# Clustered attention and two MLP layers: the first head's operands by GpSimd, its low score passes first, zero products between

### Which function is being tuned?

```python
q_assign = np.argmax(np.einsum('bhsd,hcd->bhsc', q_n, c_n), axis=-1)
k_assign = np.argmax(np.einsum('bhsd,hcd->bhsc', k_n, c_n), axis=-1)
mask = q_assign[:, :, :, None] == k_assign[:, :, None, :]
scores = scale * np.matmul(q, k.transpose(0, 1, 3, 2))
scores = np.where(mask, scores, -1000000000.0)
...                                    # softmax over the last axis
out = np.matmul(attn, v)
...
h = x @ w_in                           # layer 1, 512 -> 2048
g = np.maximum(h, 0.0) + np.log1p(np.exp(-np.abs(h)))
y = g @ w_out
...
h = x @ w_in                           # layer 2
g = h * np.minimum(np.maximum(h + 3.0, 0.0), 6.0) / 6.0
return g @ w_out
```

### What does the change do?

For head 0, the high rows of q (into `qa` and `qb`) and of k (into `ka`) are copied by GpSimd instead of DMA, so that five DMAs are left, on their own counters (`first_moved`, and two on `parts_moved`). Similarities of head 1 move to the front of the `s_ps` banks and are reduced before head 0's one-hot rows are written; the found rows go to other PSUM banks and are written in two pieces. The first two score tiles do their `qb`/`kb` pass first, the `qa`/`ka` pass afterwards. Products of a zero tile (`keep_busy`) are issued after `find_first(1)` (14) and after the first three tiles of head 0 (6 each); the 8 after the first similarities are gone.

```diff
--- before.py
+++ after.py
@@ -161,6 +161,10 @@
         qk_scaled = sem("qk_scaled")
         qk_hi_ready = [sem(f"qk_hi_ready_slot{p}") for p in range(2)]
         qk_lo_ready = [sem(f"qk_lo_ready_slot{p}") for p in range(2)]
+        first_written = sem("first_written")
+        first_moved = sem("first_moved")
+        first_q = sem("first_q")
+        first_k = sem("first_k")
         parts_moved = [sem(f"parts_moved_slot{p}") for p in range(2)]
         sims = sem("sims")
         sim_step = sem("sim_step")
@@ -214,18 +218,22 @@
         block = ctx.enter_context(nc.Block())
 
         PART_DMAS = 10
-        FIRST_DMAS = 8
+        FIRST_DMAS = 2
         PAIRS = NH // 2
         N_CONSTS = 13
         TILES = NH * NT
 
         def sim_ps(n, h):
 
-            return pt_ps[0][:, h * SIMS:(h + 1) * SIMS] if n == 1 else s_ps[h][:, S:S + SIMS]
+            return s_ps[h][:, 0:SIMS] if n == 1 else s_ps[h][:, S:S + SIMS]
 
         def turned_ps(n):
 
             return o_ps[0:OH, 0:2 * P] if n < 2 else s_ps[1][0:OH, S:S + 2 * P]
+
+        def found_ps(r, c):
+
+            return ((pt_ps[2], o_ps), (pt_ps[1], pt_ps[0]))[r][c][0:CLUSTERS, 0:SPANS[c].stop - SPANS[c].start]
 
         def blocks(tile, u):
 
@@ -382,7 +390,9 @@
             load_qk(0)
             load_qk(1)
             load_v(0)
-            place_q(sp, 0)
+            sp.wait_ge(qk_lo_ready[0], 1)
+            sp.dma_start(kb[0:D, 0].bitcast(f32), qk_lo[D:P, 0].bitcast(f32)).then_inc(first_moved, 16)
+            sp.dma_start(qb[D:ROW_OH, 0].bitcast(f32), qk_lo[LOW1:D, 0].bitcast(f32)).then_inc(first_moved, 16)
             load_qk(2)
             place_q(sp, 1)
             place_k(sp, 1)
@@ -464,6 +474,8 @@
 
                 pool.wait_ge(qk_scaled, n - 1)
                 pool.wait_ge(parts_moved[n % 2], parts_done(n - 2))
+                if n == 2:
+                    pool.wait_ge(first_moved, 48)
                 pool.tensor_copy(qk_hi[:, n % 2], qk_raw[:, n % 2]).then_inc(qk_hi_ready[n % 2], 1)
 
             def qk_low(n):
@@ -527,6 +539,11 @@
             pool.wait_ge(consts, 12)
             pool.tensor_copy(first_bf[:, :], first[:, :, :].rearrange("p j c -> p (j c)")).then_inc(consts, 1)
             pool.wait_ge(consts, N_CONSTS)
+            pool.wait_ge(qk_hi_ready[0], 1)
+            pool.tensor_copy(qb[0:D, 0], qk_hi[0:D, 0].bitcast(f32)).then_inc(first_written, 1)
+            pool.tensor_copy(ka[0:D, 0], qk_hi[D:P, 0].bitcast(f32)).then_inc(first_written, 1)
+            pool.tensor_copy(qa[0:D, 0], qk_hi[0:D, 0].bitcast(f32)).then_inc(first_written, 1)
+            pool.wait_ge(first_written, 3)
             v_split(0)
             qk_scale(2)
             for n in range(NH):
@@ -622,13 +639,17 @@
 
             act.wait_ge(consts, 5)
             split_high(0)
-            place_k_high(act, 0)
+            act.wait_ge(qk_hi_ready[0], 1)
+            act.dma_start(kb[D:K_LOW, 0].bitcast(f32), qk_hi[D + LOW1:P, 0].bitcast(f32)).then_inc(first_moved, 16)
+            act.dma_start(ka[D:ROW_OH, 0].bitcast(f32), qk_hi[D:D + LOW1, 0].bitcast(f32)).then_inc(parts_moved[0], 16)
             split_high(1)
-            place_k_low(act, 0)
+            act.wait_ge(qk_lo_ready[0], 1)
+            act.dma_start(qa[D:ROW_OH, 0].bitcast(f32), qk_lo[0:LOW1, 0].bitcast(f32)).then_inc(parts_moved[0], 16)
             act.wait_ge(tops_tr, 1)
             act.activation(first_t[:, 0], pt_ps[2][0:CLUSTERS, :].bitcast(bf16)[:, 0:S], ACT.Copy).then_inc(tops_copied, 1)
             act.wait_ge(oh_found, 1)
-            act.activation(qa[ROW_OH:K_OH, 0], s_ps[0][0:CLUSTERS, 0:S], ACT.Relu, scale=MASK).then_inc(q_rows_ready, 1)
+            act.activation(qa[ROW_OH:K_OH, 0, SPANS[0]], found_ps(0, 0), ACT.Relu, scale=MASK).then_inc(first_q, 1)
+            act.activation(qa[ROW_OH:K_OH, 0, SPANS[1]], found_ps(0, 1), ACT.Relu, scale=MASK).then_inc(q_rows_ready, 1)
             tops_copy(1)
             exps(0)
             q_rows(1)
@@ -739,7 +760,7 @@
 
                 s = sim_ps(n, h).rearrange("p (j c) -> p j c", c=CLUSTERS)
                 best = sim_max[:, h * NT:(h + 1) * NT]
-                dve.wait_ge(sims, 2 * n + (2 if n == 1 else h + 1))
+                dve.wait_ge(sims, 2 * n + h + 1)
                 if n >= 2:
                     dve.wait_ge(scores, NT * (n - 2) + h + 3)
                 dve.tensor_reduce(best, s, X, ALU.max).then_inc(sim_step, 1)
@@ -796,10 +817,11 @@
             split_low(1)
             dve.wait_ge(tops_tr, 1)
             dve.tensor_copy(first_t[:, 1], pt_ps[1][0:CLUSTERS, :].bitcast(bf16)[:, 0:S]).then_inc(first_copied, 1)
-            dve.wait_ge(oh_found, 1)
-            dve.tensor_scalar(ka[ROW_OH:K_OH, 0], s_ps[1][0:CLUSTERS, 0:S], -1.0, -1.0, ALU.add, ALU.max).then_inc(k_rows_ready, 1)
             sim_tops(1, 0)
             sim_tops(1, 1)
+            dve.wait_ge(oh_found, 1)
+            dve.tensor_scalar(ka[ROW_OH:K_OH, 0, SPANS[0]], found_ps(1, 0), -1.0, -1.0, ALU.add, ALU.max).then_inc(first_k, 1)
+            dve.tensor_scalar(ka[ROW_OH:K_OH, 0, SPANS[1]], found_ps(1, 1), -1.0, -1.0, ALU.add, ALU.max).then_inc(k_rows_ready, 1)
             row_max(0)
             k_rows(1)
             row_max(1)
@@ -864,10 +886,10 @@
 
         @block.tensor
         def _(pe):
-            def keep_busy(count):
+            def keep_busy(count, bank=o_ps):
 
                 for _ in range(count):
-                    pe.matmul(o_ps[:, 0:P], warm[:, :], warm[:, :], start=True, stop=True)
+                    pe.matmul(bank[:, 0:P], warm[:, :], warm[:, :], start=True, stop=True)
 
             pe.wait_ge(warm_ready, 1)
             keep_busy(34)
@@ -899,6 +921,19 @@
 
                 pe.wait_ge(tops_copied, n + 1)
                 pe.matmul(turned_ps(n), first_bf[0:OH, :], tops_t[0:OH, :], start=True, stop=True).then_inc(oh_found, 1)
+
+            def first_low(g):
+
+                rows = slice(g * P, (g + 1) * P)
+                for c in SPANS:
+                    pe.matmul(s_ps[g][:, c], qb[0:K_LOW, 0, rows], kb[0:K_LOW, 0, c], start=True, stop=False)
+
+            def first_high(g):
+
+                rows = slice(g * P, (g + 1) * P)
+                for c in SPANS:
+                    last = pe.matmul(s_ps[g][:, c], qa[0:K_OH, 0, rows], ka[0:K_OH, 0, c], start=False, stop=True)
+                last.then_inc(scores, 1)
 
             def score(g, extra=None):
 
@@ -1013,27 +1048,35 @@
             pe.wait_ge(cent_copied, 3)
             similarities(0, 0)
             similarities(0, 1)
-            keep_busy(8)
+            similarities(1, 0)
             pe.wait_ge(tops_ready, 2)
             for r in range(2):
                 for j in range(NT):
                     last = pe.transpose(pt_ps[2 - r][0:CLUSTERS, :].bitcast(bf16)[:, j * P:(j + 1) * P], tops[:, r, j], ident_bf[:, :])
             last.then_inc(tops_tr, 1)
-            similarities(1, 0)
+            similarities(1, 1)
             pe.wait_ge(consts, N_CONSTS)
             pe.wait_ge(tops_copied, 1)
             pe.wait_ge(first_copied, 1)
             for r in range(2):
-                for c in SPANS:
-                    last = pe.matmul(s_ps[r][0:CLUSTERS, c], first_bf[0:CLUSTERS, 0:CLUSTERS], first_t[:, r, c], start=True, stop=True)
+                for c in range(2):
+                    last = pe.matmul(found_ps(r, c), first_bf[0:CLUSTERS, 0:CLUSTERS], first_t[:, r, SPANS[c]], start=True, stop=True)
             last.then_inc(oh_found, 1)
-            similarities(1, 1)
+            pe.wait_ge(tops_ready, 4)
+            pe.wait_ge(first_moved, 48)
+            pe.wait_ge(first_written, 3)
+            first_low(0)
+            first_low(1)
+            pe.wait_ge(parts_moved[0], parts_done(0))
+            pe.wait_ge(first_k, 1)
+            pe.wait_ge(k_rows_ready, 1)
+            pe.wait_ge(first_q, 1)
+            first_high(0)
             pe.wait_ge(q_rows_ready, 1)
-            pe.wait_ge(k_rows_ready, 1)
-            score(0)
             turn_tops(1)
-            score(1)
+            first_high(1)
             find_first(1)
+            keep_busy(14, pt_ps[1])
             for n in range(NH):
                 for j in range(NT):
                     g = NT * n + j
@@ -1054,6 +1097,9 @@
                         out_product(n, 0, j - HALF_TILES)
                     elif n:
                         out_product(n - 1, 1, j)
+                    else:
+                        pe.wait_ge(q_rows_ready, 2)
+                        keep_busy(6)
 
             def first_group():
```

### Where does the old version spend its time?

How to read it: one execution, slowest core, us unless ns; L and a number is a source line. 1 busy time by engine, 2 the same in 40 slices (tenths; PEclk the granted TensorE clock), 3 DMA queues, 4 the chain that set the end, 5 groups by cost and what they waited for, 6 DMA issues and landing times.

```text
span 783.2 us, 12606 instructions
## 1 busy us (share of the span) xinstructions
PE 769.7 (98%) x3950; PEld 654.2 (84%) x3950; DVE 457.3 (58%) x850; ACT 333.2 (43%) x621; POOL 396.8 (51%) x324
## 2 busy tenths in 40 slices
PE   8999999998999999999999999999999999999998
PEld 7888998987888877888888888888888888888886
DVE  5788888887887554554445544464454444544443
ACT  4678788786777433353333533331111211121112
POOL 5347667567467175444454544444445444454441
PEclk8899999999999999999999999999999999999999
DMA  8467667678751432323233232332332423324211
GB/s 226 104 157 181 169 165 182 159 167 240 181 120 44 139 108 82 107 81 108 86 102 105 82 107 85 103 108 84 105 106 82 162 85 103 104 85 162 83 50 55
DMA packets 52908, 93.26 MB, mean 119 GB/s; under 512 B 9632, under 2 KB 16000, under 8 KB 52864
## 3 DMA queue, kind: packets, MB, share of 16 engines
q1 hardware_dynamic: 52608, 92.12, 41.0%
q10 hardware_dynamic: 256, 0.59, 0.3%
HBM read 64.42 MB, written 4.67 MB: 88 GB/s over the span
## 4 chain that ended last, share of the span: by engine, by line
PE 89%; ACT 3%; issue 2%; DVE 2%; DMA 2%; SPq 1%; ACTq 0%; POOL 0%; DVEq 0%; POOLq 0%
PE pt_ps L981 25%; PE s_ps L962 11%; PE s_ps L963 11%; PE s_ps L964 11%; PE o_ps L981 8%; PE pt_ps L929 8%; PE o_ps L949 6%; PE s_ps L915 4%; PE s_ps L917 3%; PE s_ps L886 2%; ACT probs L602 2%; DVE neg_max L764 1%; DMA oh_dram<-oh_rows 1%; ACT tops_t L586 1%; DMA kb<-qk_hi 1%
## 5 line engine op out<-in xcount | busy, mean ns | idle before, releaser
L553 POOL TENSOR_TENSOR w_in_lo<-w_in_raw,w_in_hi 128x512 fp32r<-128x512 f32 x92 | 118.8, 1291 | 278.0 <-DVE w_out_hi L786 278.0
L962 PE MATMUL s_ps<-x_hi,w_in_hi 128*128 128x512 f32 (+1 forms) x384 | 149.8, 390 | 0.7 <-POOL w_out_lo L554 0.5
L964 PE MATMUL s_ps<-x_hi,w_in_lo 128*128 128x512 f32 (+1 forms) x384 | 149.5, 389 | 0.0
L963 PE MATMUL s_ps<-x_lo,w_in_hi 128*128 128x512 f32 (+1 forms) x384 | 149.4, 389 | 0.0
L667 ACT ACTIVATE act_b<-s_ps,three 128x512 f32<-128x512 f32 x48 | 33.1, 690 | 214.4 <-PE s_ps L964 214.4
L554 POOL TENSOR_TENSOR w_out_lo<-w_out_raw,w_out_hi 128x512 fp32r<-128x512 f32 x92 | 119.0, 1294 | 0.0
L841 DVE SCALAR_TENSOR_TENSOR hid_f<-act_b,s_ps 128x512 f32<-128x512 f32 x48 | 33.0, 688 | 134.1 <-ACT act_b L667 134.1
L770 DVE TENSOR_TENSOR p_lo<-pt_ps,p_hi 128x512 fp32r<-128x512 f32 x144 | 97.0, 682 | 23.2 <-ACT p_hi L611 21.8
L611 ACT ACTIVATE p_hi<-pt_ps 128x512 fp32r<-128x512 f32 x144 | 85.8, 597 | 50.8 <-PE pt_ps L929 50.5
L839 DVE SCALAR_TENSOR_TENSOR hid_f<-s_ps,act_b 128x512 f32<-128x512 f32 x48 | 33.2, 692 | 126.8 <-ACT act_b L662 126.8
L764 DVE TENSOR_REDUCE neg_max<-s_ps 128x1 f32<-128x768 f32 x96 | 91.0, 948 | 4.5 <-PE s_ps L917 4.5
(11 more groups left out here) (123 smaller groups left out, 1387.9 us busy)
## 6 DMA issues: line engine op xcount, KB each, us to landing
w_in_raw<-in_w_in SPq DMA_DIRECT2D x96, 256.0 KB, 2.6
w_out_raw<-in_w_out SPq DMA_DIRECT2D x96, 256.0 KB, 2.8
qk_raw<-in_qk SPq DMA_DIRECT2D x16, 384.0 KB, 3.4
v_raw<-in_v SPq DMA_DIRECT2D x16, 192.0 KB, 3.9
qa<-qk_hi SPq DMA_DIRECT2D x16, 192.0 KB, 3.2
qb<-qk_hi SPq DMA_DIRECT2D x16, 192.0 KB, 3.5
inv_all<-inv_dram SPq DMA_DIRECT2D x16, 192.0 KB, 3.5
o_low<-o_sb SPq DMA_DIRECT2D x16, 192.0 KB, 2.9
```

Of the source, the lines that this page charges most:

```text
L553: pool.tensor_tensor(w_in_lo[:, s], w_in_raw[:, s], w_in_hi[:, s].bitcast(f32), ALU.subtract).then_inc(wl_ready, 1)
L962: pe.matmul(h_ps[j], w_in_hi[:, j, d], hi, start=d == 0, stop=False)
L963: pe.matmul(h_ps[j], w_in_hi[:, j, d], lo, start=False, stop=False)
L964: last = pe.matmul(h_ps[j], w_in_lo[:, j, d], hi, start=False, stop=d == DT - 1)
```

### How fast was the old version?

| | |
|---|---|
| time, median of 3 runs (lowest to highest) | 784.78 us (784.36 to 786.57) |
| the profiled execution's own time | 784.97 us |
| its span in the trace | 783.2 us |
| mean granted TensorE clock | 0.989 |
| PE busy | 769.7 us (98%) |
| VectorE busy | 457.3 us (58%) |
| GpSimd busy | 396.8 us (51%) |
| ScalarE busy | 333.2 us (43%) |
| DMA queue q1, share of 16 engines | 41.0% |

### What was expected?

It took the kernel's first head to be bound by its start-up chain, then by TensorE at half clock. Gains of 1.7 + 3.8 = 5.5 us, less 0.2 for waits, gave 779.5 us, range 777.8 to 783.3.

### What happened to the run time?

Change in run time: -0.31%.

| | before | after |
|---|---|---|
| time, median (lowest to highest), 17 runs each | 785.22 us (783.91 to 789.84) | 783.48 us (781.32 to 785.18) |
| ratio, after to before | | 0.9969, 95% interval 0.9956 to 0.9982 |
| the profiled execution's own time / span | 784.97 / 783.2 us | 781.32 / 779.6 us |
| mean granted TensorE clock in it | 0.989 | 0.996 |

The kernel is faster by 0.31%, 2.4 us by the ratio, in place of the 5.3 us that were forecast. The profiled execution is the fastest of the 17: the median of their spans is 781.7 us, at a mean clock of 0.991. So a second trace of the same kernel is read beside it.

The account below looks back on a forecast made before the run.

Parts of the forecast that it names:

- Head 0 would take 13.9 us in place of 17.7, a gain of 3.8 us.: Head 0, if the clock holds: no more than about 13.9 us in place of 17.7, a gain of 3.8 us.
- The first scores would be done 1.7 us earlier, at 12.5 us and full clock.: Start of head 0: tile 0's high pass at full clock ends near 12.5 us in place of 14.2, gaining 1.7 us.
- The gap before 12.6 us, in which the clock fell, is now filled: TensorE in the start: the gap before 12.6 us is filled, and zero products fill the wait for the first exponentials.
- the k rows, which the forecast had as what ends last: Start of head 0: VectorE's copy of the k rows, in two pieces, ends last, near 12.1 us.
- 5.5 forecast: Start and head 0 together: 1.7 + 3.8 = 5.5 us gained, passed on by TensorE at 98% busy afterwards.
- 0.2 us for waits on later transfers.: After the start and head 0: 0.2 us taken off the gain for waits on later transfers.
- Three transfers fewer, more than half of the bytes, relieve the start.: Start: three of eight early transfers, more than half their bytes, go away; GpSimd's three copies should end near 9.5 us.
- The strongest way to the other side: Start: clock falls anyway, zero products run at half clock on the path, GpSimd's copies hold VectorE's up: 785.5 us.

### Why was the prediction wrong by half?

The main cause of the measured 2.4 us: zero products bring TensorE's clock back at 16 to 18 us where the kernel before had it back at 26. Without the new zero products alone the kernel took 786.49 us in place of 783.14, and its clock was down until 28.2 us. The rest of the change gives nothing back: with it, but without those products, the kernel is at 1.0019 of the time before (1.0000 to 1.0037).

- *Head 0 would take 13.9 us in place of 17.7, a gain of 3.8 us.* Right in kind, a little large: it took 14.2 us in one trace and 14.2 in another (16.74 to 30.94, 17.77 to 31.95), a gain of 3.5 us. In both a part of the chain (21.3 to 23.8 us in the first) runs through VectorE and ScalarE, which the clock does not speed up (0.96 us for a row maximum and 0.90 for an exponential at either level).
- *The first scores would be done 1.7 us earlier, at 12.5 us and full clock.* This is the step that failed. They ended at 14.5 us in one trace and 15.1 in the other, against 14.24 before. "The gap before 12.6 us, in which the clock fell, is now filled" did not keep the clock: it fell at 9.3 and 7.5 us, earlier than the 12.3 us of before, and the search for the first centroid, the low passes and the high passes took nearly double (1.65 us for the four low passes against 0.98 in a trace at full clock). So the k rows, which the forecast had as what ends last, were waited for by nobody: they were there at 13.23 us, and the low passes ended at 13.76. The 14 zero products ran at half clock too, wholly or in part (1.49 and 1.07 us), and held the first transposes some 0.6 and 0.2 us behind the exponentials, by the chain. Nor would the clock alone have given the 1.7 us: where it held, with 16 more zero products, the first scores ended at 13.43 us, 0.8 earlier than before. Start and head 0 together give 3.0 us in the one trace and 2.0 in the other, against 5.5 forecast.
- *0.2 us for waits on later transfers.* Too small, and it hides a second limit. With 16 more zero products one execution had the clock full from the start; the first turn came 0.8 us earlier than before, but the similarities of head 2 waited for q and k, which were loaded at 14.9 us and scaled by GpSimd (2.21 us) until 17.1, and head 1 began at 30.98 us, as with the clock down. With the clock held, then, the start paid nothing to half a microsecond: head 1 began 3.0 and 3.5 us earlier than before in the two traces at full clock, not 5.5. That load did not come earlier with three transfers fewer: GpSimd began on it at 14.62 us in place of 14.08, and at 13.86 with the three copies given back to DMAs.
- *Three transfers fewer, more than half of the bytes, relieve the start.* They are half of the bytes, 192 of 384 rows, and no effect is to be seen: with the three copies given back to DMAs the kernel took 783.12 us against 783.14. What the DMAs cost is paid on the other side by VectorE, whose low parts took 1.39 and 1.43 us in place of 1.02 and 1.08 while GpSimd copied. The Trainium skill, "SBUF — State Buffer", section "SBUF: two separate sides", says that GpSimd and a VectorE operation with two SBUF inputs lock each other out of a shared port pair, and that whichever starts first has it for the whole instruction. The traces agree in kind: behind a copy of GpSimd, VectorE's 1.02 us grew to 1.39, while a cast of GpSimd took 0.51 us when it started ahead of VectorE and 1.30 when it started behind. VectorE's low part stands in the chain of the profiled execution with its 1.39 us, but with GpSimd's copies taken away the medians are the same.
- *The strongest way to the other side*, that the clock falls all the same, the zero products run at half clock on the path and GpSimd holds VectorE up, at 785.5 us: all of it happened, but it costs only the start. It left out that the zero products still bring the clock back 8 to 10 us sooner.

The forecast reckoned with one course of the clock, read off one trace. The clock's moments differ between executions of the same kernel: it fell at 7.5 us in one trace of the changed kernel and at 9.3 in the other, and over all forms with the changed start it fell at 7.5 to 11.3 us, or never, or was not up before 20; the spans of the changed kernel run from 777.7 to 783.9 us.

The Trainium skill, "TensorE: Matmul & The Clock Gate", section "Part 1: The HAM clock gate", says that the window by which the clock is set is free-running and that the warm-up is therefore "run-variable"; the traces agree, with falls 1.8 us apart in two executions of the very same kernel. They differed before anything that the change touches: the 34 zero products that open every form of the kernel took 3.50 us in the trace whose clock fell at 7.5, the last of them at the upper level, and 3.81, all at the lower, in the one whose clock fell at 9.3. So the zero products buy a chance of the upper level, and their price at the lower one (1.49 us for 14) is certain.

Why more of them left the median where it was is settled only in part. The executions that held the clock came down to 778 to 779 us, others rose to 784 or 787, and of these none was traced with the additional products. For one kind an estimate fits: at half clock a zero product takes 0.106 us (1.49 for 14), so 8 more cost 0.9 us and 28 more 3.0 in an execution whose start has no full clock at all. At a mean clock of 0.998 the longest spans are 783.0 to 783.9 us in the changed kernel, 784.0 to 784.4 with 8 more and 786.4 to 787.2 with 28 more. With 16 more it does not fit: the longest there, 784.1 to 784.6 us, have 0.988 to 0.993.

Of the 3.6 us between the two profiled spans 3.0 arise in the start and head 0; the last section tells of the rest.

### What carries over to other kernels?

Before you count a full clock into a sum, ask of each later stretch what would set its pace at full clock; here a load and GpSimd's 2.21 us stood just behind TensorE, and the start's gain ended there. Zero products pay where they end a long stretch at half clock (3.35 us here for 32 products, of which the first 14 had brought the clock back), and they belong where TensorE would wait anyway, for at half clock each takes twice as long (0.106 us against 0.056). Take several traces of a kernel whose clock changes, and compare what the runs do by median: one trace here showed a gain of 3.6 us, the runs one of 1.7 to 2.4.

### What did the runs show of the hardware?

A record of the granted clock of 1.00 ahead of the first change doesn't mean the upper level: in one execution six transposes took 1.28 us under a column that said 1.00 (0.66 us at the upper level), and its span was 783.1 us at a mean clock of 0.998. Every trace has it at its very start: in five of the eight the 34 zero products from 1.06 us on take 3.81 us, 0.112 each, under a column that says 1.00 (0.056 each at the upper level).

The busy share in the trace does not tell when the clock comes back. Without the new zero products TensorE was idle for 0.7 of the microsecond from 16 us, then busy to 1.00 in each one from 18 to 27 us with fp32 transposes, similarities and score passes, and the clock stayed at the lower level until 28.2 us. With the 14 bf16 products of 128x128 in that gap it was back at 16.1 and 17.7 us. Whether the closed gap or the kind of product did it was not tested.

A short instruction of VectorE can last until a long one of GpSimd that started before it ends. In the profiled execution after, at head 7, GpSimd's subtraction ran from 121.84 to 123.68 us, and a VectorE operation on 128x6 elements ended with it:
```profile
121.91 1.79 DVE L797 TENSOR_SCALAR row_sum<-row_sum 128x6 f32<-128x6 f32 x1
```
In the kernel before the same operation started later in GpSimd's, took 0.58 us and ended at 125.5 us, again with it. Here it stands in the chain with 1.72 us, and the distance to the kernel before shrank there from 3.0 to 2.0 us.

Near 190 us all traces have a wait that no edit of the change touches, of TensorE for head 12's one-hot rows, which are moved beside the first loads of MLP weights. The wait of TensorE from 165 to 225 us after, and the windows before and after:
```profile
PE s_ps L950 <- DMA ka<-oh_dram: 2.4, 1, 2.4
```
```profile
190.00:195.00 5.00, 2.41 (x13) 1.97 (x12) 1.83 (x3) 2.05 (x5) 4.83 (x5) 0.82 0.46 133
```
```profile
190.00:195.00 5.00, 3.74 (x24) 3.52 (x25) 2.17 (x4) 2.23 (x6) 4.61 (x4) 1.00 0.81 202
```
The wait lasts 2.4 us (2.6 before). In the trace before the clock falls behind it (0.82, and 0.84 in the next 5 us), in the trace after it does not, and in six of the eight traces taken it did. By ScalarE's exponentials, tile by tile, the distance between the two profiled executions is 3.0 us from head 1 to 122 us, 2.0 from 126 us on, and 3.7 behind the wait near 190 us. So the 3.6 us of their spans are 3.0 from the start and head 0, 1.0 lost near 124 us and 1.6 gained near 190. In the trace that held the clock with 16 more zero products, too, 2.2 of its 5.0 us against the kernel before come from that place and not from the start.
